# First x sums moved to where attention ends, Sinkhorn's rounds over eleven slots, outputs in four banks, and late x sums of four steps

## What was changed

- The steps of the first `x_sums` (phase 0) on VectorE go from the output slots 49 to 54 to slots 39 to 45; ScalarE's rounding of them no longer waits for the gate, except for one sum. The four weight differences of phase 0 are spread over slots 48 and 49.
- The gate's logits are computed one slot earlier (they wait for their x where attention still runs), and the eight rounds of Sinkhorn's iteration stand at slots 44, 46, 47, 49, 50, 52, 53, 54 instead of 46, 48, 49, 50, 52, 53, 54, 55.
- The six output tiles of a half use four PSUM banks (`y_ps` 0 and 1, `h_ps` 1, `x_ps`) instead of two; the products P1 and P7 that share the two new banks wait for the additions of output tiles 2 and 3.
- The `x_sums` of later phases take 11 steps of VectorE instead of 12, of which four instead of five are left for the last half; the two that stood ahead of output tile 1's addition stand behind those of tiles 1 and 2.

The diff without its changes to the arithmetic of single x-sum steps that repeat the pattern, and without waits that only follow them:

```diff
@@ -1033,14 +1033,14 @@
         GATE_STEPS = TOP_STEPS + ROUNDS * (ROW_STEPS + COL_STEPS)
 
         LAST_SLOT = blocks_of(0)[-1][3]
-        GATE_SLOT = LAST_SLOT - NB + 1
-        TOP_SLOT = GATE_SLOT + NB + 2
+        GATE_SLOT = LAST_SLOT - NB
+        TOP_SLOT = GATE_SLOT + NB + 1
 
         ROUND_SLOT = TOP_SLOT + 3
-        LEFT = LAST_SLOT + FC + 2 * NT - 1 - ROUND_SLOT
+        LEFT = LAST_SLOT + FC + 2 * NT - 2 - ROUND_SLOT
         round_slots = [ROUND_SLOT + -(-r * LEFT // (ROUNDS - 1)) for r in range(ROUNDS)]
 
-        def gate_tensor():
+        def gate_tensor(windows):
             slots = {}
             def logits_of(b):
                 def run(pe):
@@ -1048,6 +1048,8 @@
 
 
                         pe.wait_ge(wg_done, 3)
+                    if windows:
+                        pe.wait_ge(x_done, (b + 1) * NT)
                     if b >= 2:
 
                         pe.wait_ge(logits_copied, b - 1)
@@ -1090,7 +1092,7 @@
             for b in range(NB):
                 slots[GATE_SLOT + b] = [logits_of(b)]
             for b in range(NB):
-                slots.setdefault(TOP_SLOT - NB + b, []).append(turn_logits(b))
+                slots.setdefault(GATE_SLOT + 1 + b, []).append(turn_logits(b))
             slots[TOP_SLOT] = [turn_top]
             slots[TOP_SLOT + 1] = [spread_top]
             for r in range(ROUNDS):
@@ -1203,6 +1205,8 @@
         chain_b = [s_ps[i][:, 0:SIDE] for i in range(2)]
         chain_c = [pt_ps[:, :, :, :].rearrange("p a b c -> p (a b c)")[:, 0:SIDE],
                    x_ps[:, :, :].rearrange("p a b -> p (a b)")[:, 0:SIDE]]
+        y_banks = [y_ps[0][:, :], y_ps[1][:, :], h_ps[1][:, :], x_ps[:, :, :].rearrange("p a b -> p (a b)"),
+                   y_ps[0][:, :], y_ps[1][:, :]]
         s1, u2, u4, c11, c22, c21 = (work[:, i, :] for i in range(6))
         raw_w1 = stage[:, 0:2, :].rearrange("p a (b g j f) -> p (a b) g j f", b=2, g=2, j=2)
         raw_w1_flat = stage[:, 0:2, :].rearrange("p a (b c) -> p (a b) c", b=2)
...
@@ -1346,44 +1350,42 @@
             if i == 2:
                 then(dve.tensor_tensor(one, one, a22_lo, ALU.add))
             if i == 3:
-                then(dve.tensor_tensor(four, a12, one, ALU.subtract))
+                then(dve.tensor_tensor(one, one, a11, ALU.subtract))
             if i == 4:
-                then(dve.tensor_tensor(four, four, a12_lo, ALU.add))
+                then(dve.tensor_tensor(one, one, a11_lo, ALU.subtract))
             if i == 5:
-                then(dve.tensor_tensor(four, four, a11, ALU.add))
+                then(dve.tensor_tensor(three, a22, one, ALU.subtract))
             if i == 6:
-                then(dve.tensor_tensor(four, four, a11_lo, ALU.add))
+                then(dve.tensor_tensor(three, three, a22_lo, ALU.add))
             if i == 7:
-                then(dve.tensor_tensor(r1, one, a11, ALU.subtract))
+                then(dve.tensor_tensor(r1, one, a11, ALU.add))
             if i == 8:
-                then(dve.tensor_tensor(r1, r1, a11_lo, ALU.subtract))
+                then(dve.tensor_tensor(r1, r1, a11_lo, ALU.add))
             if i == 9:
-                then(dve.tensor_tensor(r2, a11, a21, ALU.subtract))
+                then(dve.tensor_tensor(one, a12, one, ALU.subtract))
             if i == 10:
-                then(dve.tensor_tensor(r2, r2, a11_lo, ALU.add))
-            if i == 11:
-                then(dve.tensor_tensor(r2, r2, a21_lo, ALU.subtract))
-
-        FIRST_STEPS, STEPS, AHEAD = 8, 12, 7
+                then(dve.tensor_tensor(one, one, a12_lo, ALU.add))
+
+        FIRST_STEPS, STEPS, AHEAD = 8, 11, 7
 
         def steps_until(ph):
             return 0 if ph == 0 else FIRST_STEPS + STEPS * (ph - 1)
 
         def sum_order(ph):
-            return [X_S1, X_S3, X_S2, X_S4] if ph == 0 else [X_S2, X_S1, X_S3, X_S4]
+            return [X_S1, X_S3, X_S2, X_S4] if ph == 0 else [X_S2, X_S3, X_S1, X_S4]
 
         def sum_steps(ph):
-            return {X_S1: 3, X_S3: 5, X_S2: 6, X_S4: 8} if ph == 0 else {X_S1: 3, X_S4: 7, X_S2: 9, X_S3: 12}
+            return {X_S1: 3, X_S3: 5, X_S2: 6, X_S4: 8} if ph == 0 else {X_S2: 5, X_S3: 7, X_S1: 9, X_S4: 11}
 
         def raw_sum(ph, i):
             return ({X_S1: r1, X_S3: r0, X_S2: r2, X_S4: r0} if ph == 0 else
-                    {X_S1: first_sum[:, :, :], X_S3: r2, X_S2: r1, X_S4: last_sum[:, :, :]})[i]
+                    {X_S1: r1, X_S3: last_sum[:, :, :], X_S2: first_sum[:, :, :], X_S4: first_sum[:, :, :]})[i]
 
         def round_x_sum(act, ph, i):
 
-            if ph == 0:
+            if ph == 0 and i == X_S2:
                 act.wait_ge(gate_pe, 1)
-            else:
+            elif ph > 0:
 
                 act.wait_ge(c_mm, 4 * 2 * PHASES[ph][0])
             act.wait_ge(sum_step, steps_until(ph) + sum_steps(ph)[i])
@@ -1415,6 +1417,9 @@
             sb_ = PHASES[ph][2]
             operand_ready(pe, ph, q, P1, g, begins)
             at_least(pe, hh_done, 8 * (q - 1) + (3 if g == 0 else 7))
+            if g == 1:
+
+                at_least(pe, yy_done, SUPER_TILES * (q - 1) + 3)
             side_product(pe, chain_a[g], P1, g, sb_, True, False).then_inc(a_mm, 1)
 
         def side_p2(pe, ph, q, g, begins):
...
@@ -1461,8 +1469,14 @@
             if part == 0:
                 if isinstance(q, int) and q == 0 and n < 2:
                     pe.wait_ge(y_done, Y_TILES)
+                elif n < 2:
+                    pe.wait_ge(yy_done, SUPER_TILES * q + n - 1)
+                elif n == 2:
+                    pe.wait_ge(hh_done, 8 * q + 7)
+                elif n == 3:
+                    pe.wait_ge(added, 6 * q + 6)
                 else:
-                    at_least(pe, yy_done, SUPER_TILES * q + n - 1)
+                    pe.wait_ge(yy_done, SUPER_TILES * q + n - 3)
             for f in (2 * part, 2 * part + 1):
                 if n == 0 and f % 2 == 0:
                     pe.wait_ge(w2_done, 2 * q + part + 1)
@@ -1470,7 +1484,7 @@
 
                     pe.wait_ge(hh_done, 8 * q + ([1, 3, 4, 7] if n == 0 else [5, 2, 8, 6])[f])
                 cols = slice(n * P, (n + 1) * P)
-                mm = products(pe, y_ps[n % 2][:, :], ((hh_hi[:, f, cols], hh_lo[:, f, cols]),
+                mm = products(pe, y_banks[n], ((hh_hi[:, f, cols], hh_lo[:, f, cols]),
                                                       (w2_hi[:, 4 * hf + f, :], w2_lo[:, 4 * hf + f, :])),
                               f == 0, f == FC // 2 - 1)
             if part == 1:
...
@@ -1661,21 +1678,21 @@
             dve.wait_ge(yy_mm, SUPER_TILES * q + n + 1)
             if begins and hf == 0 and ph >= 2:
 
-                dve.tensor_scalar(acc_tile(m), y_ps[n % 2][:, :], share, None, ALU.mult).then_inc(yy_done, 1)
+                dve.tensor_scalar(acc_tile(m), y_banks[n], share, None, ALU.mult).then_inc(yy_done, 1)
             else:
-                dve.scalar_tensor_tensor(acc_tile(m), y_ps[n % 2][:, :], share, acc_tile(m),
+                dve.scalar_tensor_tensor(acc_tile(m), y_banks[n], share, acc_tile(m),
                                          ALU.mult, ALU.add).then_inc(yy_done, 1)
 
         def pass_vector(dve, ph, p, begins=False, ends=False):
             for hf in range(2):
                 q = 2 * p + hf
-                more = not is_last_half(q)
-                add_c11(dve, q, 0)
+                more, new = not is_last_half(q), begins and hf == 0
+                add_c11(dve, ph, q, 0, new)
                 rest_of_quarter(dve, q, 1, 0, 0, 0, c11)
                 add_c22(dve, q, 0)
                 rest_of_quarter(dve, q, 2, 0, 1, 1, c22)
                 rest_of_quarter(dve, q, 3, 0, 1, 0, chain_a[0])
-                add_c11(dve, q, 1)
+                add_c11(dve, ph, q, 1, new)
                 add_c21(dve, q, 0)
                 rest_of_quarter(dve, q, 4, 1, 0, 0, c11)
                 rest_of_quarter(dve, q, 5, 0, 0, 1, c21)
@@ -1696,9 +1713,6 @@
                 if ahead and hf == 0 and ph + 1 >= 2:
 
                     dve.wait_ge(x2_done, 8 * ph)
-                if ahead and hf == 1:
-                    x_sum_step(dve, ph + 1, AHEAD)
-                    x_sum_step(dve, ph + 1, AHEAD + 1)
                 for n in range(1, SUPER_TILES):
                     add_output(dve, ph, p, hf, n, begins)
                     if turns and n < SUPER_TILES - 1:
@@ -1708,14 +1722,16 @@
                             x_sum_step(dve, ph + 1, i)
                     if ahead and hf == 1 and n == 1:
                         rest_of_x_sum(dve, ph + 1, X_S2)
+                        x_sum_step(dve, ph + 1, AHEAD)
+                    if ahead and hf == 1 and n == 2:
+                        rest_of_x_sum(dve, ph + 1, X_S3)
+                        x_sum_step(dve, ph + 1, AHEAD + 1)
+                    if ahead and hf == 1 and n == 3:
                         x_sum_step(dve, ph + 1, AHEAD + 2)
-                    if ahead and hf == 1 and n == 2:
+                        x_sum_step(dve, ph + 1, AHEAD + 3)
```

(49 more changed lines are left out.)

## What the kernel has to compute

```python
# attention: B=2, H=8, S=768, D=64, 8 global and 96 local keys, ALiBi bias
a = softmax(scale * q @ k.T + bias, where=keep); x = a @ v     # x: [1536, 512]

def _moe_ref(x, w_gate, w1, w2):          # E=8, w1 [8,512,1024], w2 [8,1024,512]
    logits = x @ w_gate
    logits = logits - logits.max()
    P = np.exp(logits)
    for _ in range(8):
        P /= P.sum(1, keepdims=True) + 1e-09
        P /= P.sum(0, keepdims=True) + 1e-09
        P *= N / E
    out = np.zeros((N, D), dtype=np.float32)
    for e in range(E):
        h = np.maximum(x @ w1[e], 0.0)
        out += P[:, e:e + 1] * (h @ w2[e])
    return out

def _moe2_ref(x, domain_probs, w1, w2):   # E=4, the same with given shares
    p = domain_probs / (domain_probs.sum(-1, keepdims=True) + 1e-09)
    out = np.zeros((N, D), dtype=np.float32)
    for e in range(E):
        h = np.maximum(x @ w1[e], 0.0)
        out += p[:, e:e + 1] * (h @ w2[e])
    return out
```

## The kernel as it stood

| what | before |
|---|---|
| median of 3 runs | 1663.82 us |
| the profiled execution's own time | 1662.59 us |
| its span in the profile | 1660.8 us |
| mean granted TensorE clock | 0.993 |
| TensorE (PE) busy | 1623.8 us (98%) |
| VectorE (DVE) busy | 1054.7 us (64%) |
| ScalarE (ACT) busy | 678.3 us (41%) |
| GpSimd (POOL) busy | 758.0 us (46%) |
| chain that ended last | PE 93%, DVE 6%, issue 1% |

### One profiled run, no edit

The page is one execution under the profiler, slowest core; times in us unless marked ns, Lnnn a source line. Parts: engine busy times, 40 slices in busy tenths (PEclk is TensorE's granted clock), DMA queues, the critical chain, the costliest instruction groups (busy, mean ns, idle before and its releaser), DMA issues.

```text
span 1660.8 us, 24854 instructions
## 1 busy us (share of the span) xinstructions
PE 1623.8 (98%) x8423; PEld 1437.3 (87%) x8423; DVE 1054.7 (64%) x1720; ACT 678.3 (41%) x1371; POOL 758.0 (46%) x475
## 2 busy tenths in 40 slices
PE   7999988999999999999999999999999999999999
PEld 5887767899899899889889889888989988988988
DVE  7778547656556556876656656668655668664663
ACT  4655323334344344344434434434433434443442
POOL 3334122544544544534544544545454454463461
PEclk7999999999999999999999999999999999999999
DMA  5443301112212212121122122121211212212210
GB/s 166 141 122 119 103 1 52 59 68 76 65 61 76 69 58 76 51 76 66 62 76 71 55 76 74 52 76 52 77 61 67 76 52 88 101 51 77 76 51 38
DMA packets 70927, 121.13 MB, mean 73 GB/s; under 512 B 5824, under 2 KB 18112, under 8 KB 70848
## 3 DMA queue, kind: packets, MB, share of 16 engines
q1 hardware_dynamic: 69760, 118.02, 21.4%
q10 hardware_dynamic: 1088, 2.10, 0.5%
HBM read 116.96 MB, written 3.15 MB: 72 GB/s over the span
## 4 chain that ended last, share of the span: by engine, by line
PE 93%; DVE 6%; issue 1%; ACT 0%; DMA 0%; SPq 0%; DVEq 0%; ACTq 0%
PE y_ps L904 15%; PE y_ps L903 15%; PE y_ps L902 15%; PE h_ps L902 9%; PE h_ps L903 9%; PE h_ps L904 9%; PE s_ps L903 2%; PE s_ps L902 2%; PE x_ps L903 2%; PE s_ps L904 2%; PE pt_ps L904 2%; PE pt_ps L903 2%; PE pt_ps L902 2%; PE x_ps L904 2%; PE x_ps L902 2%; PE x_ps L638 1%
## 5 line engine op out<-in xcount | busy, mean ns | idle before, releaser
L1307 POOL TENSOR_TENSOR w_lo<-stage,w_hi 128x1024 fp32r<-128x1024 f32 x88 | 223.1, 2556 | 445.3 <-ACT w_hi L1302 445.3
L902 PE MATMUL y_ps<-w_hi,hh_hi 128*128 128x512 f32 x1056 | 413.7, 392 | 9.5 <-DVE acc L1666 9.5
L904 PE MATMUL y_ps<-w_hi,hh_lo 128*128 128x512 f32 x1056 | 413.6, 392 | 0.0
L903 PE MATMUL y_ps<-w_lo,hh_hi 128*128 128x512 f32 x1056 | 412.8, 391 | 0.0
L1288 POOL TENSOR_TENSOR w_ops<-stage,w_ops 128x512 fp32r<-128x512 f32 x176 | 264.7, 1514 | 307.3 <-ACT w_ops L1283 307.3
L1645 DVE SCALAR_TENSOR_TENSOR hh_lo<-work,hh_hi 128x384 fp32r<-128x384 f32 x264 | 279.3, 1058 | 71.7 <-ACT hh_hi L1576 37.4
L1666 DVE SCALAR_TENSOR_TENSOR acc<-y_ps,gate,acc 128x512 f32<-128x512 f32 x168 | 126.1, 751 | 203.3 <-PE y_ps L904 202.1
L902 PEld LDWEIGHTS y_ps<-w_hi,hh_hi 128*128 128x128 f32 x1056 | 198.3, 188 | 50.8 <-DVE acc L1666 13.3
L1544 ACT ACTIVATE work<-h_ps 128x384 f32<-128x384 f32 x88 | 43.3, 492 | 480.8 <-PE h_ps L904 480.8
L904 PEld LDWEIGHTS y_ps<-w_hi,hh_lo 128*128 128x128 f32 x1056 | 198.1, 188 | 42.0
L903 PEld LDWEIGHTS y_ps<-w_lo,hh_hi 128*128 128x128 f32 x1056 | 198.2, 188 | 36.5
(11 more groups left out here) (204 smaller groups left out, 2954.6 us busy)
## 6 DMA issues: line engine op xcount, KB each, us to landing
stage<-moe_w SPq DMA_DIRECT2D x88, 1024.0 KB, 5.0
v_sb<-v_windows SPq DMA_DIRECT2D x24, 256.0 KB, 3.2
k_raw<-k_twice SPq DMA_DIRECT2D x24, 256.0 KB, 2.9
k_sb<-k_windows SPq DMA_DIRECT2D x12, 256.0 KB, 2.6
q_raw<-q_twice SPq DMA_DIRECT2D x24, 128.0 KB, 3.2
result<-acc SPq DMA_DIRECT2D x12, 256.0 KB, 2.0
stage<-moe_w SPq DMA_DIRECT2D x4, 512.0 KB, 5.1
stage<-moe_w ACTq DMA_DIRECT2D x4, 512.0 KB, 4.3
```

The costliest lines, as they stand in the source:

```text
L902: pe.matmul(dst, w_hi, m_hi, start=first, stop=False, skip_group_check=adds_on)
L903: pe.matmul(dst, w_hi, m_lo, start=False, stop=False, skip_group_check=adds_on)
L904: return pe.matmul(dst, w_lo, m_hi, start=False, stop=last, skip_group_check=adds_on)
L1307: pool.tensor_tensor(lo, raw, hi.bitcast(F32), ALU.subtract).then_inc(w2_done, 1)
```

## Measured

The kernel now needs 1.5% less time.

The kernel after the change takes 1638.28 us (median of 4 runs, 1637.42 to 1638.65) against 1663.56 us for the kernel before beside it: 25.3 us less, a ratio of 0.9848 with a 95% interval of 0.9836 to 0.9861. The forecast was 1648 us with a range of 1644 to 1655 us: the direction was right, the size too small by 10 us.

The account below looks back on a forecast made before the run. TensorE, busy for 98% of the span, was taken to bound the kernel, so only waits and slow stretches could be won. 1663.8 us less 9 at the borders and 7 in expert 0 gave about 1648 us, range 1644 to 1655.

Parts of the forecast that it names:

- The borders: Three borders between phases: with four banks and later x-sum steps, 9 of 9.5 us of TensorE's addition waits come back.
- The other halves gain nothing: Halves that end at no border: they lose nothing to output additions before the change and gain nothing.
- The waits for gate: Last block of expert 0, before the column sums: 7.9 us of TensorE waits, of which 2.5 us were left.
- the 3.0 us ahead of the first product of phase 0 stays: TensorE's gap between expert 0 and phase 0: 3.0 us, claimed to remain, so no gain.
- The clock was counted once: Expert 0, the 7.60 us after the long gate wait: granted clock 0.78, about 1.7 us to win back.
- The strongest way to the other side: Hidden-tile slots: moved sums take 2.05 instead of 0.95 us, VectorE falls 12 us behind, both gains lost: about 1666 us.

## Review

### Why the direction was right and the size was not

**The main cause.** The change took away waits of TensorE, in two places of about equal size. With the part in expert 0 alone the kernel took 1651.8 us, 12.5 us less than before; the rest of the change, four banks and fewer and later x-sum steps, gave another 13.5 us on top, nearly all at the borders between phases. TensorE is busy for 98% of the span before, so a wait removed there is time won.

**The borders: right in cause, a little small in size.** The forecast said that 9 of the 9.5 us of waits for output additions would come back. All 9.5 us went, and each border half became 3.6 us shorter (34.8 to 31.16 us), 10.9 us in three. The 1.4 us on top of the idle time are matmuls that took longer and count as busy: TensorE was busy for 31.62 us in each of these halves before and for 31.16 us after. The forecast credited four banks and the later steps together. Either suffices for the waits: with two banks and the later, fewer steps the kernel took 1640.4 us and no product waited for an addition, with four banks and the early steps 1638.35 us, the time of the kernel after.

**"The other halves gain nothing": this missed by 1.4 us.** The 40 halves that end at no border last 1247.8 us together in every kernel with two banks (the one before, the one with the part in expert 0 alone, and the one with two banks put back) and 1246.3 to 1246.7 us in every kernel with four.

**The waits for gate: right in cause.** The forecast left 2.5 of 7.9 us; 1.4 us were left. The cause was the one named: VectorE had the sums in its way. With the sums put back in the output slots and all else as after the change, the kernel took 1645.6 us and waited 6.8 us for gate; with the sums moved and the old slots of the rounds it waited only 1.5 us.

**The step that failed: "the 3.0 us ahead of the first product of phase 0 stays".** It did not: the gap is 0.3 us after the change, and the clock no longer falls behind it. The forecast took a gap that no semaphore explains for a fixed cost. The runs fit a cost of about 3.5 us that starts when TensorE's sequencer passes its last wait of expert 0 (for the gate of the last column sum) and that queued matmuls can cover:

| kernel | gate ready for the last sum | first product of phase 0 | from one to the other | gap |
|---|---|---|---|---|
| before (sum last, and waiting) | 268.51 us | 272.01 us | 3.5 us | 2.99 us |
| sums moved, old round slots (sum last, gate just ahead of it) | 259.86 us | 263.24 us | 3.4 us | 2.56 us |
| last round moved back alone (sum last, gate long ready) | 258.58 us | 262.43 us | 3.9 us | 0.69 us |
| sums put back, new round slots (sum waiting, 12 products behind it) | 265.16 us | 268.61 us | 3.5 us | none listed |
| after (12 products behind the sum) | 258.21 us | 261.77 us | 3.6 us | 0.27 us |

Before the change the last column sum stood behind the last product and waited for gate, so nothing was queued while TensorE went on to phase 0. Moving it one slot forward put 12 products, about 3 us of work, behind it. With the old slots of all eight rounds and the sums moved, the kernel took 1642.6 us, 3.0 to 4.4 us more than after the change (the kernel before beside it was 1.3 us slower than beside the kernel after): 2.3 us of gap and about 1.5 us of clock. With only the last round back behind the last product, where gate is early, it cost 1.4 us, 0.4 of them in this gap. It is the wait in the last place that costs.

What the 3.5 us consist of is narrowed by the view of the DMA queues. From the release to the first product the kernel before moves one packet (queue and kind: packets, MB, share of 16 engines):

```profile
q8 instruction: 1, 0.02, 1.9%
```

It stands about 1 us behind the release, and so it does in the kernel after and in the one with the old round slots; the view does not tell which engine it was for. The Trainium skill says in "Runtime: NRT & Kernel Launch", section "Instruction fetch mechanics", that a taken branch whose target is outside the current window needs a fetch of the target page by DMA before execution goes on. By that rule the gap would belong to the exit from the If around expert 0, and the trace agrees as far as the packet goes; a kernel without the If was not tried, so how the rest of the 3.5 us is made up stays open.

**The clock was counted once and had fallen twice.** Before the change the granted clock dropped to its lower level (1.2 GHz) behind the wait of 4.8 us and again behind the gap of 3.0 us. The second fall was not in the forecast. This is the second window:

```profile
272.00:276.00 4.00, 3.99 (x14) 3.99 (x15) 0.04 (x1) 1.44 (x2) 0.37 (x1) 0.57 0.03 8
```

That is the kernel before in the first 4 us of phase 0 (length; busy us of PE, PEld, DVE, ACT, POOL; clock; DMA; GB/s): TensorE is busy for 3.99 us at a clock of 0.57, 1.7 us lost by the granted share. The products themselves say a little less. The first twelve of phase 0 took 3.75 us before (272.01 to 275.76) and 2.22 us after (261.77 to 263.99), 1.5 us less; the two output slots behind the long wait for gate took 7.38 us before (248.42 to 255.80), while the same two after the change took 6.62 us (245.57 to 252.19) with 0.74 us of waiting in them, again 1.5 us less.

The terms between attention and phase 0 are then 6.5 us of waits for gate, 2.7 us of gap and 3.0 us of clock, 12.2 us; in the traces, from the last product of attention but one to the thirteenth product of phase 0, 78.50 us became 66.39, 12.1 us less. (To VectorE's first addition of phase 0 it is 11.8 us, since that addition began 0.4 us behind its products in the kernel after and not in the kernel before.) The forecast had 7.

**The sum.** 16 us were forecast: 9 at the borders and 7 in expert 0. The traces show 10.9 and 11.8 us, 1.4 us from four banks in the 40 other halves, and 0.4 us in the last half and the output, whose cause the runs do not show. The largest part of the shortfall is the exit into phase 0: 2.7 us of gap and 1.5 us of clock behind it.

**The strongest way to the other side did not come.** It was that the moved sums would take 2.05 us each and hold up the hidden tiles. They ran at 0.95 us each, in a stretch where GpSimd was busy for only 2.39 of 35 us, and no wait of TensorE for VectorE's low parts of the hidden tiles is listed.

### What to carry to other kernels

Put the last wait of a stage some microseconds of queued work ahead of the stage's end: what follows a wait in the last place stands in the open, and here that cost 2.7 us of gap and a fall of the clock on top. When idle time of TensorE is priced, look at the window behind every gap for a slow stretch, and add it where there is one. Two cures for one wait (more banks, and slow steps moved behind the addition) are not two gains: either took the border waits away here, and the banks gave some 2 us more elsewhere and at the borders together.

### What the runs showed of the hardware

- Behind gaps of 4.79, 4.45, 2.99 and 2.56 us around expert 0's end the clock fell to its lower level, each time at a cost of 1.5 to 1.7 us. A gap's length alone does not settle it: at the first border before the change gaps of 2.30 and 0.88 us left the clock at 1.00 from 702 to 710 us, while with the part in expert 0 alone a gap of the same 2.30 us at the second border (1131.75 us) was followed by 0.57 for 4 us, and that half lasted 35.25 instead of 34.79 us.
- The gap at the exit is not TensorE's alone: VectorE, with the last round's rest as its last work of expert 0, sat idle for 2.98 us in front of phase 0 with nothing shown that it waited for.
- VectorE's step on 128x768 took 0.95 us alone and 1.9 to 2.05 us where GpSimd worked beside it. The Trainium skill says in "SBUF — State Buffer", section "Terms", that the two engines share a pair of ports which one of them holds for a whole instruction; by that rule such steps wait for GpSimd's, and these durations agree: GpSimd's instructions beside the step of 2.05 us lasted 1.61 and 1.98 us.
